# Windowed attention ahead of two matrix stages: v as the stationary operand, and probabilities divided on GpSimd

### What is the reference?

```python
scores = q @ k.T / sqrt(64)                       # 2 x 8 x 768 x 768
scores = where(sink | in_window, scores, -1e9)
a = exp(scores - max(scores)); a = a / (sum(a) + 1e-9)
x = heads_side_by_side(a @ v)                      # 1536 x 512
x = (relu(x @ w_in) ** 2) @ w_out
out = mixture_of_top2_experts(x)                   # w1: 8 x 512 x 1024, w2: 8 x 1024 x 512
```

### Which lines change?

The output matmul takes v as its stationary operand and the turned probabilities as its moving one, so that it comes out with the head width on partitions and needs no turn; the probabilities are divided by their sums before, by GpSimd, in place. VectorE's division and TensorE's turn are gone. There are four buffers of probabilities in place of three, and scores, masks and exponentials run 3 batches ahead in place of 2. VectorE inverts the sums of batch n+2 at the head of iteration n. The output alternates between two PSUM banks. GpSimd's 16 weight splits are spread over its batches 8 to 20. The first stores of the experts wait until the first unit's rows are all loaded.

```diff
-BUFS = 3
+BUFS = 4
+AHEAD = BUFS - 1
-        MAIN, REST, PV, TURNED = 4, 5, 6, 7
+        MAIN, REST, PV = 4, 5, [6, 7]
+        SPLIT_AT = [8 + q * 13 // 16 for q in range(16)]
...
+            def s_norm(n):                                        # GpSimd
+                pool.wait_ge(s_inverted, n + 1)
+                for u in range(4):
+                    a = probs_of(n)[:, u, :]
+                    pool.tensor_scalar(a, a, s_inv[:, n % BUFS, u:u + 1], None, ALU.mult).then_inc(s_normed, 1)
+            with pool.If(short == 1):
+                for n in range(BATCHES):
+                    s_norm(n)
+                    for q in range(16):
+                        if SPLIT_AT[q] == n:
+                            split(q)
...
+                if u == 0:
+                    pool.wait_ge(xg_in, 16 * UT)                  # GpSimd, ahead of the stores
...
             def s_high(n):                                        # ScalarE
-                act.wait_ge(s_oT, n + 1)
-                act.activation(batch_out(xT_hi, n), ps[:, TURNED, 0:2 * P], ACT.Copy).then_inc(x_hi_done, 1)
+                act.wait_ge(s_pv, n + 1)
+                act.activation(batch_out(xT_hi, n), ps[:, PV[n % 2], 0:2 * P], ACT.Copy).then_inc(x_hi_done, 1)
...
-                s_soften(0)
-                s_soften(1)
+                for n in range(AHEAD):
+                    s_soften(n)
                 s_copy_main(0)
                 for n in range(BATCHES):
-                    if n + 2 < BATCHES:
-                        s_soften(n + 2)
+                    if n + AHEAD < BATCHES:
+                        s_soften(n + AHEAD)
...
-            def s_norm(n):                                        # VectorE
-                dve.wait_ge(s_inverted, n + 1)
-                dve.wait_ge(s_pv, n + 1)
-                dve.tensor_tensor(o_sb[:, n % 2, :, :], ps[:, PV, 0:2 * P].rearrange("p (u d) -> p u d", u=4),
-                                  s_inv[:, n % BUFS, :].unsqueeze(2).to_broadcast([P, 4, DH]), ALU.mult).then_inc(s_normed, 1)
...
                 s_mask(0)
                 s_mask(1)
+                s_invert(0)
+                s_mask(2)
+                s_invert(1)
                 s_copy_tail(0)
-                s_invert(0)
                 for n in range(BATCHES):
                     if n + 2 < BATCHES:
-                        s_mask(n + 2)
+                        s_invert(n + 2)
+                    if n + AHEAD < BATCHES:
+                        s_mask(n + AHEAD)
                     if n + 1 < BATCHES:
                         s_copy_tail(n + 1)
-                        s_invert(n + 1)
-                    s_norm(n)
...
             def s_transpose(n):                                   # TensorE
-                    pe.wait_ge(s_exp, 4 * n + u + 1)
+                    pe.wait_ge(s_normed, 4 * n + u + 1)
...
             def s_output(n):
-                if n >= 1:
-                    pe.wait_ge(s_normed, n)
-                for u in range(4):
-                    st, hh = u // 2, u % 2
-                    for chunk, (rows, v_t) in enumerate(((P, v_sb), (TAIL, vt_sb))):
-                        for h in range(2):
-                            t = 2 * (n % PB * 2 + st) + h
-                            m = pe.matmul(ps[h * HQ:(h + 1) * HQ, PV, u * DH:(u + 1) * DH],
-                                          s_probsT[0:rows, n % 2, 2 * u + chunk, h * HQ:(h + 1) * HQ], v_t[0:rows, slot, t, hh, :],
-                                          start=(chunk == 0), stop=(chunk == 1))
+                if n >= 2:
+                    pe.wait_ge(x_lo_done, n - 1)
+                for st in range(2):
+                    for h in range(2):
+                        t = 2 * (n % PB * 2 + st) + h
+                        for chunk, (rows, v_t) in enumerate(((P, v_sb), (TAIL, vt_sb))):
+                            for hh in range(2):
+                                at = st * P + h * HQ
+                                m = pe.matmul(ps[hh * DH:(hh + 1) * DH, PV[n % 2], at:at + HQ], v_t[0:rows, slot, t, hh, :],
+                                              s_probsT[0:rows, n % 2, 2 * (2 * st + hh) + chunk, h * HQ:(h + 1) * HQ],
+                                              start=(chunk == 0), stop=(chunk == 1))
-            def s_turn(n):
-                pe.wait_ge(s_normed, n + 1)
-                if n >= 1:
-                    pe.wait_ge(x_lo_done, n)
-                for st in range(2):
-                    t = pe.transpose(ps[:, TURNED, st * P:(st + 1) * P],
-                                     o_sb[:, n % 2, 2 * st:2 * st + 2, :].rearrange("p u d -> p (u d)"), ident[:, :])
-                t.then_inc(s_oT, 1)
...
                 s_score(1)
                 keep_warm(8)
+                s_score(2)
                 s_transpose(0)
                 for n in range(BATCHES):
-                    if n + 2 < BATCHES:
-                        s_score(n + 2)
+                    if n + AHEAD < BATCHES:
+                        s_score(n + AHEAD)
...
                     s_output(n)
-                    if n >= 1:
-                        s_turn(n - 1)
-                layer1(0, 1, True, range(4))
-                s_turn(BATCHES - 1)
-                layer1(0, 1, True, range(4, 3 * DC))
+                layer1(0, 1, True)
```

More of the change, by code:

```diff
@@ L142, in build @@
         v_sb = att1.place("v_sb", [P, 2, V_TILES, 2, DH], F32)
-        o_sb = att1.place("o_sb", [P, 2, 4, DH], F32)
+        s_probs3 = att1.place("s_probs3", [P, 4, COLS], F32)
         lens_raw = att1.place("lens_raw", [P, 4], I32)
@@ L152, in build, with probs_of @@
         short_mem = Memory(nc, att2.at, att2.end)
-        s_probs = short_mem.place("s_probs", [P, BUFS, 4, COLS], F32)
+        s_probs = short_mem.place("s_probs", [P, BUFS - 1, 4, COLS], F32)
+        def probs_of(n):
+            return s_probs3[:, :, :] if n % BUFS == BUFS - 1 else s_probs[:, n % BUFS, :, :]
         pt_at = short_mem.at
@@ L240, in build @@
         short_ready = sem("short_ready")
-        s_scores, s_masked, s_exp, s_added, s_inverted, s_T, s_T_main, s_T_tail, s_pv, s_normed, s_oT = (
-            sem("s_" + n) for n in ["scores", "masked", "exp", "added", "inverted", "T", "T_main", "T_tail", "pv", "normed",
-                                    "oT"])
+        s_scores, s_masked, s_exp, s_added, s_inverted, s_T, s_T_main, s_T_tail, s_pv, s_normed = (
+            sem("s_" + n) for n in ["scores", "masked", "exp", "added", "inverted", "T", "T_main", "T_tail", "pv", "normed"])
         m_l1, m_relu, m_sq, m_hi, m_lo, m_l2 = (sem("m_" + n) for n in ["l1", "relu", "sq", "hi", "lo", "l2"])
@@ L542, in _, with split @@
             short = pool.value_load(is_short[:, :], min_val=0, max_val=1)
+            n_split = [0]
+            QUARTER = PIECE // 4
+            def split(q):
+                i, k = q // 4, q % 4
+                if k == 0:
+                    pool.wait_ge(mlp_w_in[i], 16)
+                cols = slice(i * PIECE + k * QUARTER, i * PIECE + (k + 1) * QUARTER)
+                pool.tensor_copy(w_hi[:, 0, cols], w_raw[:, 0, cols]).then_inc(pool_steps, 1)
+                pool.wait_ge(pool_steps, POOL_STEPS + q + 1)
+                pool.tensor_tensor(w_lo[:, 0, cols], w_raw[:, 0, cols], w_hi[:, 0, cols].bitcast(F32),
+                                   ALU.subtract).then_inc(mlp_w_split, 1)
+            def s_norm(n):
[9 more added lines that the diff above has]
+                            split(q)
             with pool.If(short == 0):
@@ L658, in s_soften @@
                 for u in range(4):
-                    a = s_probs[:, buf, u, :]
+                    a = probs_of(n)[:, u, :]
                     act.wait_ge(s_masked, 4 * n + u + 1)
@@ L923, in s_mask @@
                     qt = n % PB * 2 + st
-                    dve.tensor_tensor_reduce(s_probs[:, buf, u, :], ps[:, 2 * (n % 2) + hh, st * COLS:(st + 1) * COLS],
+                    dve.tensor_tensor_reduce(probs_of(n)[:, u, :], ps[:, 2 * (n % 2) + hh, st * COLS:(st + 1) * COLS],
                                              bias[:, min(qt, 2), :], -SCALE, 3.0e38, ALU.add, ALU.min,
@@ L954, in s_invert @@
                 dve.reciprocal(s_inv[:, buf, :], s_inv[:, buf, :]).then_inc(s_inverted, 1)
-            def s_norm(n):
-                dve.wait_ge(s_inverted, n + 1)
-                dve.wait_ge(s_pv, n + 1)
-                dve.tensor_tensor(o_sb[:, n % 2, :, :], ps[:, PV, 0:2 * P].rearrange("p (u d) -> p u d", u=4),
-                                  s_inv[:, n % BUFS, :].unsqueeze(2).to_broadcast([P, 4, DH]), ALU.mult).then_inc(s_normed, 1)
             def s_low(n):
                 dve.wait_ge(x_hi_done, n + 1)
-                dve.tensor_tensor(batch_out(xT_lo, n), ps[:, TURNED, 0:2 * P], batch_out(xT_hi, n).bitcast(F32),
+                dve.tensor_tensor(batch_out(xT_lo, n), ps[:, PV[n % 2], 0:2 * P], batch_out(xT_hi, n).bitcast(F32),
                                   ALU.subtract).then_inc(x_lo_done, 1)
```

(9 more changed lines are left out.)

### Where does the old version spend its time?

The page is one execution under the profiler, slowest core; times in us unless marked ns, Lnnn a source line. Parts: engine busy times, 40 slices in busy tenths (PEclk is TensorE's granted clock), DMA queues, the critical chain, the costliest instruction groups (busy, mean ns, idle before and its releaser), DMA issues.

```text
span 722.1 us, 12496 instructions
## 1 busy us (share of the span) xinstructions
PE 701.0 (97%) x4972; PEld 622.5 (86%) x4972; DVE 315.1 (44%) x755; ACT 278.1 (39%) x550; POOL 118.9 (16%) x137
## 2 busy tenths in 40 slices
PE   8999999999999999999999799999999999999996
PEld 7878878888788887888879599999999999999984
DVE  6888744522322423124555046534435262625310
ACT  4767734422222222222441144434444443535411
POOL 4167000000000040000502202011020303011122
PEclk9999999999999999999999899999999999999999
DMA  8889309940000030004426417273563717191133
GB/s 250 257 296 302 123 4 327 388 138 1 0 1 1 0 120 0 0 0 151 185 64 262 144 37 211 99 265 65 188 142 119 211 53 256 23 312 27 23 40 46
DMA packets 40100, 92.66 MB, mean 128 GB/s; under 512 B 6762, under 2 KB 7018, under 8 KB 40042
## 3 DMA queue, kind: packets, MB, share of 16 engines
q1 hardware_dynamic: 33368, 78.21, 31.7%
q0 software_dynamic: 6528, 13.66, 9.4%
q10 hardware_dynamic: 146, 0.00, 0.0%
HBM read 67.03 MB, written 24.82 MB: 127 GB/s over the span
## 4 chain that ended last, share of the span: by engine, by line
PE 93%; ACT 2%; DVE 1%; POOL 1%; issue 1%; DMA 1%; POOLq 0%; SPq 0%; ACTq 0%; DVEq 0%
PE ps L1552 20%; PE ps L1473 17%; PE ps L1398 17%; PE ps L1584 15%; PE ps L1567 5%; PE ps L1368 4%; PE ps L1336 3%; PE ps L1349 2%; PE ps L1540 2%; PE ps L1596 1%; PE ps L1350 1%; PE ps L1380 1%; PE ps L1490 1%; PE ps L1484 1%; DMA xg<-expert_rows 1%
## 5 line engine op out<-in xcount | busy, mean ns | idle before, releaser
L1164 DVE TENSOR_TENSOR w_lo<-w_raw,w_hi 128x2048 fp32r<-128x2048 f32 x36 | 82.6, 2294 | 31.6 <-ACT w_hi L754 31.5
L596 POOL DMA_INDIRECT out<-y_sb,meta_tok x32 | 52.2, 1632 | 264.3 <-ACT y_sb L820 143.1
L1225 DVE SCALAR_TENSOR_TENSOR hT_lo<-ps,hT_hi 128x416 fp32r<-128x416 f32 (+2 forms) x64 | 37.7, 591 | 120.4 <-ACT hT_hi L794 120.0
L934 DVE SCALAR_TENSOR_TENSOR g_sb<-ps,g_sb 128x512 f32<-128x512 f32 x48 | 33.2, 692 | 120.7 <-ACT g_sb L682 120.2
L682 ACT ACTIVATE g_sb<-ps 128x512 f32<-128x512 f32 x48 | 28.8, 599 | 146.9 <-PE ps L1398 146.9
L1473 PE MATMUL ps<-w_hi,gT_hi 128*128 128x512 f32 x192 | 75.9, 395 | 2.0 <-issue 1.4
L1473 PE MATMUL ps<-w_lo,gT_hi 128*128 128x512 f32 x192 | 75.6, 394 | 0.0
L1473 PE MATMUL ps<-w_hi,gT_lo 128*128 128x512 f32 x192 | 74.7, 389 | 0.0
L1584 PE MATMUL ps<-hT_hi,w_hi 128*128 128x416 f32 x192 | 69.5, 362 | 0.0
L754 ACT ACTIVATE w_hi<-w_raw 128x2048 fp32r<-128x2048 f32 x36 | 68.9, 1915 | 0.0
L1584 PE MATMUL ps<-hT_lo,w_hi 128*128 128x416 f32 x192 | 67.5, 351 | 0.0
(11 more groups left out here) (180 smaller groups left out, 1208.7 us busy)
## 6 DMA issues: line engine op xcount, KB each, us to landing
w_raw<-w SPq DMA_DIRECT2D x32, 1024.0 KB, 9.5
v_sb<-v SPq DMA_DIRECT2D x8, 832.0 KB, 5.1
expert_rows<-pad_rows SPq DMA_DIRECT2D x24, 262.0 KB, 6.9
xg<-expert_rows SPq DMA_DIRECT2D x24, 212.9 KB
w_raw<-w_in SPq DMA_DIRECT2D x4, 1024.0 KB, 9.1
w_raw<-w_out SPq DMA_DIRECT2D x4, 1024.0 KB, 10.0
out<-pad_rows SPq DMA_DIRECT2D x16, 256.0 KB, 9.5
vt_sb<-v_tail SPq DMA_DIRECT2D x8, 480.0 KB, 7.0
```

The lines of the kernel that those rows point to most:

```text
L596: pool.indirect_dma_start(out=out, out_offset=bass.IndirectOffsetOnAxis(ap=meta_tok[0:rows, s, t:t + 1], axis=0), in_=y_sb[0:rows, n % 2, ...
L934: dve.scalar_tensor_tensor(g_sb[:, b, :], ps[:, l1_bank(f, first), :], 0.0, g_sb[:, b, :], ALU.max, ALU.mult)\
L1164: dve.tensor_tensor(piece(w_lo, s, i), piece(w_raw, s, i), piece(w_hi, s, i).bitcast(F32), ALU.subtract).then_inc(ready, 1)
L1225: dve.scalar_tensor_tensor(hT_lo[:, fs[0]:fs[-1] + 1, cols], ps[:, H_BANKS[i % 3], 0:len(fs) * n].rearrange("p (f s) -> p f s", s=n), 0.0, ...
```

### How long did it take before?

| | us |
|---|---|
| time, median of 3 runs | 728.15 |
| the profiled execution's own time | 723.94 |
| its span | 722.1 |
| PE busy in the span | 701.0 (97%) |
| DVE busy | 315.1 (44%) |
| ACT busy | 278.1 (39%) |
| POOL busy | 118.9 (16%) |
| mean granted clock of TensorE | 0.994 |

### What happened to the run time?

Run time went up by 3.1%.

The kernel after takes 749.74 us (median of 4 runs, 749.41 to 751.05), the one before, run beside it, 727.4 us. The ratio is 1.0311, 95% interval 1.0272 to 1.0351: slower by 22 us. The profiled execution took 749.96 us, its span 748.2 us. The profiled execution of the kernel before was one of its fastest (723.94 us, span 722.1), so between the two traces the difference is 26 us and not 22.

A forecast was written before the change was run, and what follows sets the result against it. The prediction took a ScalarE-VectorE cycle of 3.49 us a batch as attention's bound. 728 us plus 6 (inversion), 2 (drain) and 2.5 (additions waiting for GpSimd) gave about 738 us, range 727 to 746.

The forecast's parts named there:

- The bound of attention before: Attention: a cycle over ScalarE and VectorE sets the pace, 3.49 us a batch; TensorE is only just as long.
- The rival's 718 us: Attention: TensorE was the real bound, so 24 batches lose 0.45 us each, giving 718 us; faster was given 0.13.
- The inversion at the head of the iteration: VectorE in attention: inverting the sums now stands between low part and mask, 0.28 us over 21 cycles, about 6 us more.
- The collisions of VectorE's addition with GpSimd: Attention: the sum's addition waits while GpSimd works, mostly hidden until now, in full in the cycle: 2 to 3 us more.
- should just keep up: GpSimd in attention: four multiplications, 1.2 to 1.6 us a batch, between splits; 3.6 us a batch while splitting, close to the cycle.
- Filling "about even": Start of attention: filling takes about as long as before.
- the drain 2 us: End of attention: one batch more of transposes and outputs behind the last exponentials, some 2 us.
- The first stores and the stages behind attention: After attention: the matrix stages only move, and the experts' later first stores cost nothing.

### Why was the prediction wrong: GpSimd's multiplications take 2 to 2.6 times what was put down?

The forecast was slower, at 738 us in a range of 727 to 746; 749.74 was measured, 22 us above the kernel before in place of 10. The main cause is GpSimd: it multiplies the probabilities of a batch in 3.1 us and not in 1.2 to 1.6, and with the weight splits that it also does it needs 5.05 us for a batch that the other engines finish in 3.76. Point by point:

**The bound of attention before.** The prediction said that a cycle over ScalarE and VectorE (exponentials, copy, high part, low part, next mask) sets 3.49 us a batch, and that TensorE is only just as long. This held. With TensorE's turn of rows gone, one multiplication a batch on GpSimd and the inversion of the sums behind the masks, the undisturbed step from one batch to the next took 3.45 us, against 3.48 before; had TensorE been the bound, it would have been about 3.0. VectorE was busy 12.5 of 20 us in that stretch (20 to 40 us), so its own work was not the bound either. The rival's 718 us was never near.

**The inversion at the head of the iteration, 0.28 us a batch, 6 us in all.** The mechanism held, the sum did not. The undisturbed step became 3.76 us, both in the kernel after and in the kernel before with only the inversion moved. That move alone cost 2.9 us in the total (729.13 against 726.01 us), half of what was put down: the waits for other things, which lengthened some steps by 4.1 us in all, shrank to 2.0 us, and the time from the last batch to layer 2 by 0.6 us.

**The collisions of VectorE's addition with GpSimd, 2 to 3 us more.** This was wrong in sign for the kernel after. The addition took 8.7 us in all before and 4.5 us after (362 and 188 ns each), though GpSimd is busy nearly all the time from 40 us on: its longest was 350 ns, where before, beside the split's subtraction, it had been 1262. In the trace after, seven additions begin only 0.14 to 0.18 us before the end of a subtraction, and none begins earlier in one; the others that meet GpSimd lie beside its multiplications and take 150 to 350 ns. That is the rhythm of this kernel and no rule: with one multiplication a batch the longest addition was 1189 ns, 7.4 us in all. The Trainium skill ("GPSIMD Engine Reference", Specifications) says that VectorE and GpSimd contend for SBUF interfaces when VectorE's instruction has two SBUF inputs or is in a 2-port mode. The trace before agrees for the addition beside a subtraction (150 ns undisturbed, 1262 at the longest). Beside GpSimd's multiplications by a column it hardly shows: six additions of the kernel after that lie within such multiplications took 150 to 160 ns. Where VectorE did the multiplications itself, the longest took 1331 ns beside the splits in place of 314; no trace shows in which mode it ran.

**GpSimd "should just keep up".** This is the step that failed, and the main cause. Four multiplications a batch were put down at 1.2 to 1.6 us, so 0.3 to 0.4 us each, without a row for such an instruction, and GpSimd's work at 3.6 us a batch; they take 801 ns each, 3.1 us a batch. With one weight split (a cast and a subtraction), 1.95 us, GpSimd needs 5.05 us a batch where the cycle needs 3.76, and in batches 8 to 20, which have 16 splits, it sets the pace: from 40 us on it is busy 19 to 19.7 of 20 us. With the same products made by one instruction a batch, which takes 1.57 us, the kernel took 731.52 in place of 749.74 us. So 17 to 18 of the 22 us are GpSimd's time (17 by the ratios to the kernel before, 18 by the medians). At 1.57 us a batch, which is what the prediction had put down, GpSimd did keep up: it waited 25.4 us for the sums in all of attention, where it waits 5.9 in the kernel after. That it is the bound in the kernel after is seen from the other side too: with the inversion moved behind the masks and nothing else changed, GpSimd waited 4.9 us more for the sums and the kernel took 4.3 us longer.

The Trainium skill ("GPSIMD Engine Reference", Engine selection) says that one-input work on GpSimd runs roughly at line rate and two-input work about twice as slow as on VectorE. The split's cast is near that (609 ns for 512 columns); the multiplication by a column of scalars is not (801 ns for 208), and the two-input form was the faster here (1573 ns for 832). The measurement decides.

**Filling "about even", the drain 2 us.** Filling lost 1.3 us by the trace after, and the drain, from the last batch's first exponential to layer 2, 2.9 us; with one multiplication a batch it was 1.0 and 0.6 us. So the drain's 2 us were near in the kernel after, but mostly for the slow multiplications and not for the one more batch.

**The rest, about 5 us.** With one multiplication the kernel is still 5.5 us above the one before. Its trace starts layer 2 7.6 us later (its profiled execution is 7.6 us above that of the kernel before): 1.0 us in filling, 6.0 in the loop and 0.6 in the drain. In the loop are the longer cycle and the scores' waits for keys (3.2 us there), but the parts do not add up one by one: with the inversion out of the cycle the undisturbed step falls to 3.45 us, yet the kernel takes 733.63 us. TensorE then waits 5.7 us for keys, and the batches with a split stay at 3.79 us, as GpSimd has 3.5 us of work in them and waits 0.31 us for the sums. The prediction had no term for the keys. A pair's keys are now needed one batch sooner, while their load still stands in the same queue behind the last pair's v, which waits for the outputs, and a 1 MB piece of weights. That the scores' lead causes it is not shown: no kernel had the change with scores two batches ahead.

**The first stores and the stages behind attention.** Free, as was said: 25.1 of the span's 26.1 us are lost before layer 2 starts.

### What carries over to other kernels?

Work moved to an engine that looks idle needs a price from a row of that very instruction on that engine, and then a sum for each batch with what the engine has to do already; here the idle engine became the bound with 5.05 us a batch. In a loop with fixed program orders look for the cycle that crosses engines: 0.3 us put between a wait and the instruction that the other engine waits for counts in every step, while the same 0.3 us in the slack counted nothing in the kernel before, and taking work off an engine outside the cycle gained nothing here. A shorter step is only worth what the next limit lets through, here the loads of the keys and GpSimd's share of a batch.

### What did the runs show of the hardware?

- GpSimd multiplied 128 x 208 fp32 by a column of scalars in 801 ns (792 to 812 over 96), four of them in 3.14 us, and 128 x 832 by a broadcast tensor in 1573 ns (1567 to 1581 in the two kernels that did it so). These runs don't tell whether the difference is a fixed cost of an instruction or a cost of a column.
- VectorE did the same 208 columns in 314 ns. Beside the splits on GpSimd the two kernels in which it did differ: with the inversion behind the masks its multiplications took up to 1331 ns and GpSimd's casts 625 in the mean; with the inversion ahead of them its multiplications took 328 at most, but its additions 461 and GpSimd's casts 907 in the mean (150 and 609 undisturbed).
- TensorE's granted clock was 0.83 to 0.91 of full, as the mean over 20 us at its two levels of 1.2 and 2.4 GHz, in the stretches from 40 to 100 us of the kernel after, in which it waited for GpSimd, and 1.00 from 120 us on, in the MLP. Where VectorE divided and the inversion was late, it was down to 0.74 from 40 to 60 us. No run separates a cost of it; TensorE was not the bound there.
